# Leaky activation built whole in its bank, without the linear mix matrix, in an attention and two-MLP kernel

**Trace summary.** One profiled execution on the slowest core, in us unless ns is written; L12 is line 12 of the kernel. 1 busy time (PEld: TensorE's weight loads), 2 busy tenths in 40 slices (PEclk: granted clock), 3 DMA queues, 4 the chain that ended last, 5 costly groups with the idle time before them and its releaser, 6 DMA issues.

```text
span 1294.8 us, 19643 instructions
## 1 busy us (share of the span) xinstructions
PE 1282.9 (99%) x5642; PEld 1053.8 (81%) x5642; DVE 980.0 (76%) x1733; ACT 909.6 (70%) x1579; POOL 415.4 (32%) x322
## 2 busy tenths in 40 slices
PE   8999999999999999999999999999999999999998
PEld 6778888888888888888888888888888888888886
DVE  7897777877868778677777786776877768778765
ACT  4966777777677777776677767777776767777765
POOL 5835315043152240531513405225043151340400
PEclk8999999999999999999999999999999999999999
DMA  9000000000000010000000100000000000000000
GB/s 380 20 17 25 30 12 24 24 8 33 8 24 24 8 32 16 16 33 8 24 24 8 33 8 24 24 13 28 16 16 33 8 24 24 8 24 8 17 17 9
DMA packets 17935, 36.81 MB, mean 28 GB/s; under 512 B 3456, under 2 KB 3584, under 8 KB 17280
## 3 DMA queue, kind: packets, MB, share of 16 engines
q1 hardware_dynamic: 17632, 36.54, 8.4%
q10 hardware_dynamic: 288, 0.07, 0.0%
HBM read 30.22 MB, written 6.39 MB: 28 GB/s over the span
## 4 chain that ended last, share of the span: by engine, by line
PE 95%; DVE 2%; DMA 1%; ACT 0%; issue 0%; POOL 0%; SPq 0%; ACTq 0%; POOLq 0%
PE ps_y L860 14%; PE ps_y L856 14%; PE ps_y L857 14%; PE ps_h L856 13%; PE ps_h L857 13%; PE ps_h L860 13%; PE ps_x L856 2%; PE ps_x L860 2%; PE ps_x L857 2%; PE ps_s L856 2%; PE ps_s L857 2%; PE ps_s L860 2%; DMA kv_raw<-kvT 1%; DVE g_lo L755 0%; DVE a_lo L750 0%; DVE g_lo L765 0%
## 5 line engine op out<-in xcount | busy, mean ns | idle before, releaser
L755 DVE SCALAR_TENSOR_TENSOR g_lo<-ps_h,g_hi 128x512 fp32r<-128x512 f32 x384 | 262.2, 688 | 191.8 <-ACT g_hi L540 186.6
L386 POOL TENSOR_TENSOR s_sb<-s_sb,max_sb 128x512 f32<-128x512 f32 x138 | 178.5, 1331 | 679.3 <-DMA max_sb<-max_row 679.3
L544 ACT ACTIVATE g_full<-ps_h 128x512 f32<-128x512 f32 x384 | 229.6, 599 | 190.8 <-PE ps_h L860 180.2
L540 ACT ACTIVATE g_hi<-ps_h 128x512 fp32r<-128x512 f32 x384 | 226.2, 595 | 145.8 <-PE ps_h L860 145.2
L860 PE MATMUL ps_y<-g_lo,down_hi 128*128 128x512 f32 x768 | 299.5, 390 | 1.6 <-DVE g_lo L765 1.3
L856 PE MATMUL ps_y<-g_hi,down_hi 128*128 128x512 f32 x768 | 299.0, 389 | 0.1
L857 PE MATMUL ps_y<-g_hi,down_lo 128*128 128x512 f32 x768 | 298.8, 389 | 0.0
L765 DVE TENSOR_TENSOR g_lo<-g_full,g_hi 128x512 fp32r<-128x512 f32 x384 | 265.7, 698 | 42.5 <-ACT g_hi L548 35.9
L860 PEld LDWEIGHTS ps_y<-g_lo,down_hi 128*128 128x128 f32 x768 | 144.2, 188 | 33.4 <-DVE g_lo L765 2.8
L856 PEld LDWEIGHTS ps_y<-g_hi,down_hi 128*128 128x128 f32 x768 | 144.2, 188 | 30.9 <-issue 0.8
L398 POOL TENSOR_TENSOR exp_sum<-exp_sum,s_sb 128x512 f32<-128x512 f32 x92 | 140.4, 1526 | 89.3 <-ACT s_sb L513 88.7
(11 more groups left out here) (171 smaller groups left out, 1715.5 us busy)
## 6 DMA issues: line engine op xcount, KB each, us to landing
kv_raw<-kvT SPq DMA_DIRECT2D x12, 512.0 KB, 7.0
inv_sb<-inv_row SPq DMA_DIRECT2D x24, 256.0 KB, 3.0
outT<-out_sb SPq DMA_DIRECT2D x24, 256.0 KB, 2.0
q_raw<-qT SPq DMA_DIRECT2D x23, 256.0 KB, 2.7
max_sb<-max_row SPq DMA_DIRECT2D x23, 256.0 KB, 3.1
w_raw<-w_out SPq DMA_DIRECT2D x1, 1024.0 KB, 8.5
g_full<-w_in1T SPq DMA_DIRECT2D x1, 1024.0 KB, 10.5
w_raw<-w_in SPq DMA_DIRECT2D x1, 1024.0 KB, 12.5
```

The source lines that it names most:

```text
L386: nc.gpsimd.tensor_tensor(s_sb[:, c, :], s_sb[:, c, :], max_sb[:], ALU.subtract).then_inc(diff_done, 1)
L540: nc.scalar.activation(g_hi[:, f % RING, :], ps_h[:, f % RING, :], ACT.Relu).then_inc(act_done, 1)
L544: nc.scalar.activation(g_full[:, f % RING, :], ps_h[:, f % RING, :], ACT.Gelu_apprx_sigmoid).then_inc(act_done, 1)
L755: nc.vector.scalar_tensor_tensor(g_lo[:, f % RING, :], ps_h[:, f % RING, :], 0.0, f32(g_hi[:, f % RING, :]), ALU.max, ALU.subtract).then_i ...
```

**Starting point.**

| What | Value |
|---|---|
| median of 3 runs | 1296.01 us (1295.91 to 1296.17) |
| the profiled execution, its own time | 1296.63 us |
| the profiled execution, span | 1294.8 us |
| PE busy (share of the span) | 1282.9 us (99%) |
| PEld busy | 1053.8 us (81%) |
| DVE busy | 980.0 us (76%) |
| ACT busy | 909.6 us (70%) |
| POOL busy | 415.4 us (32%) |
| mean granted TensorE clock | 0.997 |
| chain that ended last, share of PE | 95% |

**Computes.**

```python
kv_pool = kv.reshape(B, H // r, r, W // r, r, C).mean(axis=(2, 4))      # r = 4
k = v = kv_pool.reshape(B, -1, C) @ w_sr
s = (q @ k.transpose(0, 2, 1)) / sqrt(C)
a = exp(s - s.max(-1)); a /= a.sum(-1) + 1e-09
x = a @ v                                                               # (12288, 128)
h = x @ w_in;  g = maximum(h, 0) + alpha * minimum(h, 0);  x = g @ w_out        # first MLP
h = x @ w_in2; g = h * (1 / (1 + exp(-1.702 * h)));        out = g @ w_out2     # second MLP
```

**Patch.** The mix matrix and its passes go. The leaky activation is built whole in the bank: ScalarE writes slope times h into `bent`, VectorE writes the maximum of h and `bent` back into the bank, ScalarE rounds it to `g_hi`, and VectorE subtracts for `g_lo`. The bank's columns of w_in1 are turned in sign and the rows of w_out1 scaled so that this also holds for slopes above 1. Gelu is written into its own bank, and all 16 of its roundings are made by ScalarE. The low parts of the exponentials, and the high parts of three of six, go from VectorE and ScalarE to GpSimd. The rounding of the queries goes from VectorE to ScalarE. The side work stands at other chunks; the first three ups of the second MLP stand ahead of the scores in every tile, high passes first. The load of the Exp table stands behind the first leaky operations of the next tile. At the start the 16 products for the mix are replaced by six matmuls whose result isn't used. The spread of the maximum is issued ahead of that of the inverse.

The diff, cut:

```diff
-    EXP_AT = {7: 0, 9: 1, 10: 2, 12: 3, 13: 4, 15: 5}
-    LO_AT = {8: 0, 10: 1, 11: 2, 13: 3, 14: 4}
-    ATTEND_AT = {11: 0, 13: 1, 14: 2}
+    EXP_AT = {3: 0, 4: 1, 6: 2, 7: 3, 9: 4, 10: 5}
+    ATTEND_AT = {9: 0, 11: 1, 13: 2}
+    HI_ON_POOL = (0, 2, 4)
     QUERIES_AT = 6
-    SCORES_AT = {2: 0, 4: 1, 5: 2, 7: 3, 8: 4, 10: 5}
+    SCORES_AT = {0: 0, 1: 1, 3: 2, 4: 3, 5: 4, 7: 5}
     ATTENDED_AT = 4
-    SUMS_AT = (5, 6, 7)
-    MAX_AT = (11, 12, 13)
+    SUMS_AT = (11, 12, 13)
+    MAX_AT = (8, 9, 10)
 
     FIRST_EXP_AT = {9: 0, 10: 1, 11: 2, 12: 3, 13: 4, 14: 5}
-    FIRST_LO_AT = {10: 0, 11: 1, 12: 2, 13: 3, 14: 4}
     FIRST_ATTEND_AT = {13: 0, 14: 1, 15: 2}
-    FIRST_SUMS_AT = 6
-    FIRST_MAX_AT = 3
+    FIRST_SUMS_AT = (7, 8)
+    FIRST_MAX_AT = (3, 4)
     FIRST_QUERIES_AT = 8
 
     W2_HI_AT = {3: 3, 4: 4, 5: 5, 6: 6, 7: 7}
     WARM_UP = 18
-    CAST_ON_ACT = (1, 3, 5, 7, 9, 11, 13, 15)
+    KEEP_WARM = 6
...
-        w_in1T_sb = g_full[:].rearrange("p r n -> p (r n)")
+
+        bent = sign_row[:].rearrange("p (r n) -> p r n", r=RING)
...
+            def sign_columns(i):
+                nc.gpsimd.tensor_tensor(w_raw[0][:, piece(i)], w_raw[0][:, piece(i)], sign_row[:, piece(i)],
+                                        ALU.mult).then_inc(up0_signed, 1)
...
+            def weights_hi(b, c):
+                pool.wait_ge(exp_done, b * KC + (KC + c + 1))
+                if c >= A_RING:
+                    pool.wait_ge(attended, b * KC + (KC + c - A_RING + 1))
+                nc.gpsimd.tensor_tensor(a_hi[:, c % A_RING, :], s_sb[:, c, :],
+                                        f32(ones[:, 0:1]).broadcast_to([P, TOK]), ALU.mult).then_inc(pool_hi_made, 1)
+
+            def weights_lo(b, c):
+
+                if on_pool(b, c):
+                    weights_hi(b, c)
+                    pool.wait_ge(pool_hi_made, hi_on_pool(b, c))
+                else:
+                    pool.wait_ge(a_hi_made, hi_on_act(b, c))
+                nc.gpsimd.tensor_tensor(a_lo[:, c % A_RING, :], s_sb[:, c, :], f32(a_hi[:, c % A_RING, :]),
+                                        ALU.subtract).then_inc(a_split, 1)
+
+            def add_exponentials(b, c):
+
+                pool.wait_ge(exp_done, b * KC + (KC + c + 1))
+                if c > 1:
+                    pool.wait_ge(exp_sum_done, b * (KC - 1) + (c - 1))
+                elif not first(b):
+
+                    pool.wait_ge(sum_steps, b * STEPS + 1)
+                nc.gpsimd.tensor_tensor(exp_sum[:], (s_sb[:, 0, :] if c == 1 else exp_sum[:]), s_sb[:, c, :],
+                                        ALU.add).then_inc(exp_sum_done, 1)
+
+            def split_and_sum(b):
+                weights_lo(b, 0)
+                weights_lo(b, 1)
+                add_exponentials(b, 1)
+                weights_lo(b, 2)
+                weights_lo(b, 3)
+                if isinstance(b, int):
+                    add_exponentials(b, 2)
+                else:
+                    queries_lo(b + 2)
+                weights_lo(b, 4)
+                weights_lo(b, 5)
+                for c in range(3 if isinstance(b, int) else 2, KC):
+                    add_exponentials(b, c)
...
-            def first_scaled(j):
-
-                if j == 0:
-                    act.wait_ge(alpha_in, DMA)
-                    act.wait_ge(down0_weighed, 1)
-                nc.scalar.activation(w_raw[1][:, cols(j)], w_raw[1][:, cols(j)], ACT.Copy,
-                                     scale=alpha_sb[:, j:j + 1]).then_inc(down0_begun, 1)
-
-            def relu_hi(t, f):
+            def store_signs():
+                act.wait_ge(sign_made, 1)
+                act.dma_start(sign_rows, signs[:]).then_inc(sign_stored, DMA)
+
+            def bend(t, f):
                 act.wait_ge(up_done, t * UPS + (f + 1))
-                nc.scalar.activation(g_hi[:, f % RING, :], ps_h[:, f % RING, :], ACT.Relu).then_inc(act_done, 1)
+                nc.scalar.activation(bent[:, f % RING, :], ps_h[:, f % RING, :], ACT.Copy,
+                                     scale=slope[:, f:f + 1]).then_inc(bent_made, 1)
+
+            def begin_bend(t):
+                bend(t, 0)
+                bend(t, 1)
+                leaky_hi(t, 0)
+                bend(t, 2)
+                leaky_hi(t, 1)
+
+            def leaky_hi(t, f):
+                act.wait_ge(leaky_done, t * CH + (f + 1))
+                nc.scalar.copy(g_hi[:, f % RING, :], ps_h[:, f % RING, :]).then_inc(act_done, 1)
 
             def gelu(t, f):
                 act.wait_ge(up_done, t * UPS + (CH + f + 1))
-                nc.scalar.activation(g_full[:, f % RING, :], ps_h[:, f % RING, :],
+                nc.scalar.activation(ps_h[:, f % RING, :], ps_h[:, f % RING, :],
                                      ACT.Gelu_apprx_sigmoid).then_inc(act_done, 1)
-                if f in CAST_ON_ACT:
-                    act.wait_ge(act_done, t * UPS + (CH + f + 1))
-                    nc.scalar.copy(g_hi[:, f % RING, :], g_full[:, f % RING, :]).then_inc(act_cast, 1)
+
+            def gelu_hi(t, f):
+                act.wait_ge(act_done, t * UPS + (CH + f + 1))
+                nc.scalar.copy(g_hi[:, f % RING, :], ps_h[:, f % RING, :]).then_inc(act_cast, 1)
...
                 for f in range(LAG, CH):
-                    relu_hi(t, f)
+                    bend(t, f)
+                    leaky_hi(t, f - 1)
                     if attend and f in exp_at:
                         exponentials(t, exp_at[f])
-                        exponentials_hi(t, exp_at[f])
-                    if first(t) and f == FIRST_QUERIES_AT:
-                        first_queries_hi(2)
+                        if not on_pool(t, exp_at[f]):
+                            exponentials_hi(t, exp_at[f])
+                    if score and f == (FIRST_QUERIES_AT if first(t) else QUERIES_AT):
+                        queries_hi(t + 1)
                     if first(t) and f in W2_HI_AT:
                         second_hi(W2_HI_AT[f])
+                leaky_hi(t, CH - 1)
                 nc.scalar.activation(warm_out[:], warm[:], ACT.Gelu_apprx_sigmoid)
...
+                    gelu_hi(t, f)
                 if attend:
+                    begin_bend(t + 1)
                     nc.scalar.activation(warm_out[:], warm[:], ACT.Exp)
-                    for f in range(LAG):
-                        relu_hi(t + 1, f)
...
-            def relu_lo(t, f):
+            def leaky(t, f):
+                dve.wait_ge(bent_made, t * CH + (f + 1))
+                nc.vector.tensor_tensor(ps_h[:, f % RING, :], ps_h[:, f % RING, :], bent[:, f % RING, :],
+                                        ALU.max).then_inc(leaky_done, 1)
+
+            def leaky_lo(t, f):
                 dve.wait_ge(act_done, t * UPS + (f + 1))
-                nc.vector.scalar_tensor_tensor(g_lo[:, f % RING, :], ps_h[:, f % RING, :], 0.0,
-                                               f32(g_hi[:, f % RING, :]), ALU.max, ALU.subtract).then_inc(g_split, 1)
-
-            def gelu_parts(t, f):
-                if f in CAST_ON_ACT:
-                    dve.wait_ge(act_cast, t * CASTS_ACT + (casts_before(f, True) + 1))
-                else:
-                    dve.wait_ge(act_done, t * UPS + (CH + f + 1))
-                    nc.vector.tensor_copy(g_hi[:, f % RING, :], g_full[:, f % RING, :]).then_inc(dve_cast, 1)
-                    dve.wait_ge(dve_cast, t * CASTS_DVE + (casts_before(f, False) + 1))
-                nc.vector.tensor_tensor(g_lo[:, f % RING, :], g_full[:, f % RING, :], f32(g_hi[:, f % RING, :]),
+                nc.vector.tensor_tensor(g_lo[:, f % RING, :], ps_h[:, f % RING, :], f32(g_hi[:, f % RING, :]),
+                                        ALU.subtract).then_inc(g_split, 1)
+
+            def gelu_lo(t, f):
+                dve.wait_ge(act_cast, t * CH + (f + 1))
+                nc.vector.tensor_tensor(g_lo[:, f % RING, :], ps_h[:, f % RING, :], f32(g_hi[:, f % RING, :]),
                                         ALU.subtract).then_inc(g_split, 1)
 
             def attended_lo(u):
@@ -772,35 +829,26 @@
             def divide(t):
                 dve.wait_ge(y_complete, t * 2 + 1)
                 dve.wait_ge(inv_in, t * DMA + DMA)
-                if first(t) or last(t):
-                    nc.vector.tensor_tensor(y_hi[:], ps_y1[:], inv_sb[:], ALU.mult).then_inc(y_hi_made, 1)
+                nc.vector.tensor_tensor(y_hi[:], ps_y1[:], inv_sb[:], ALU.mult).then_inc(y_hi_made, 1)
                 nc.vector.tensor_tensor(y_full[:], ps_y1[:], inv_sb[:], ALU.mult).then_inc(y_made, 1)
+                dve.wait_ge(y_hi_made, t + 1)
                 dve.wait_ge(y_made, t + 1)
-                if not (first(t) or last(t)):
-                    nc.vector.tensor_copy(y_hi[:], y_full[:]).then_inc(y_hi_made, 1)
-                dve.wait_ge(y_hi_made, t + 1)
                 nc.vector.tensor_tensor(y_lo[:], y_full[:], f32(y_hi[:]), ALU.subtract).then_inc(y_split, 1)
...
                 for f in range(LAG, CH):
```

(196 more changed lines are left out.)

30 lines of the change are left out of this document (2 added, 28 removed).

**Effect.**

| | before | after |
|---|---|---|
| median, us | 1296.09 (4 runs, 1295.91 to 1296.2) | 1412.98 (4 runs, 1412.05 to 1413.1) |
| ratio | 1 | 1.09 (95% interval 1.0887 to 1.0913) |
| span of the profiled execution, us | 1294.8 | 1410.2 |
| one steady tile, us | 52.45 | 57.47 |

The kernel became 117 us slower. The prediction had the direction; the time lies 51 us above the top of its range. Where it went, read from the spacing of the table loads on ScalarE (two a tile): 6.8 us up to the first Gelu phase, 2.1 us in the next period, 20 x 5.02 = 100.5 us in twenty steady tiles, 7.3 us in the last two whole periods, and 1.3 us less at the end; in sum 115.4 us, the difference of the spans.

What follows compares the result with a forecast made beforehand. The prediction took TensorE to bound the steady tile; -0.7 + 1.4 + 1.2 = +1.9 us a tile, over 22 tiles +42 us, less a little for overlap, gave 1333 us, 8 in 10 between 1300 and 1362.

Steps and rivals of the forecast that it cites:

- the price of the leaky phase: Leaky phase of each steady tile: TensorE waits expected at 0.5 to 2 us, entered in the sum as 1.2 us.
- two passes of 0.69 us: Leaky phase: VectorE needs 1.38 us a chunk against TensorE's 1.36 us, so it can't catch up before the attention passes.
- a late start of 1.2 to 1.7 us: Leaky phase: the moved 1.28 us table load makes ScalarE late for the output copy and chunk 3.
- the lag of three chunks: Leaky phase: a buffer between TensorE and the later steps, said to leave roughly 1.1 us.
- The Gelu phase: Scores beginning ahead of the second MLP's chunks: TensorE waits entered in the sum as 1.4 us a tile.
- two scores standing side by side around one bank: Scores 0 and 1 share a bank, so TensorE waits 0.8 us for ScalarE's copy between them.
- ScalarE being behind: At the next two scores, ScalarE's Gelu, rounding and copy in turn cost 0.4 to 0.9 us more.
- The three mix passes: Removed from TensorE's path in each of 24 tiles: a gain of 0.68 us a tile, 16 us in all.
- The exponentials split by GpSimd: Attention side work: the split was said to come in time, as the exponentials start earlier; no cost entered.
- The start: Beginning of the kernel: its time was said to change by under 3 us either way.
- The sum of 42 us: All steady tiles: -0.7 + 1.4 + 1.2 = +1.9 us a tile, over 22 tiles.
- trimmed to 37 us: Whole kernel: a little taken off the 42 us because waits overlap, giving the forecast of 1333 us.

**Why the prediction had the right side and too small a size.**

**Main cause: ScalarE's second pass in the leaky phase.** The changed kernel took 1412.98 us against 1296.09 us. With ScalarE's multiplication by the slope left out and VectorE's two passes kept, it took 1327.07 us, and TensorE's waits in the leaky phase fell from 3.5 us a tile to none. So 86 of the 117 us hang on this one pass. In the trace of a steady tile ScalarE works from 565.4 us to the end of the rounding that starts at 583.1 us with a single pause of 0.38 us: for each of eleven chunks 0.58 us for the slope pass and 0.47 us for the rounding, with six exponentials, three of their roundings, the queries' rounding and the copy of the output among them, 17.7 us. TensorE's work for those chunks is 11 x 1.36 us and two attention products of 0.68 us, 16.3 us. No run put this side work at other chunks, so how much of the waits the same pass would cost with the exponentials spread wider stays open.

**The step that failed: the price of the leaky phase, 1.2 us a tile, measured 3.5 us.** The prediction argued from VectorE, whose two passes of 0.69 us make 1.38 us against TensorE's 1.36 us, and took ScalarE's share to be a late start of 1.2 to 1.7 us, mostly hidden by the lag of three chunks. ScalarE's own second pass for each chunk stood in no term; it was put at nothing without a reason. In its place the runs showed:
- VectorE was not the limit. Its back-to-back passes start 0.60 us apart, less than their length of 0.69 us, so it keeps up; with its maximum left out the kernel still took 1401.48 us.
- ScalarE's late start and its pace add up, and the lag did not hide the late start. With the load of the Exp table put back ahead of the first leaky operations ScalarE began chunk 3 0.7 us late instead of 1.7 us, and the kernel took 1389.05 us, 23.9 us less, which is 1.0 us a steady tile; waits of 2.4 us a tile were left.
- The slope pass is also the longest of ScalarE's passes out of the bank, 0.70 us against 0.59 us, since its scale is read from a value per partition; with one constant it took 606 ns, and the kernel 1393.36 us, 19.6 us less. The Trainium skill states this in "ScalarE: Activation LUTs", section "What ACT_TABLE_LOAD costs": each pointer operand of this kind adds about 93 ns. The traces agree, with 90 ns.

**The Gelu phase: 1.4 us a tile forecast, 1.9 to 2.05 us measured.** The size was a quarter to a third too low, and the reason held only in part. The forecast put 0.8 us on two scores standing side by side around one bank and the rest on ScalarE being behind. The trace has 0.89 us at the first of these and the rest at the later scores. But that wait was no cause of the time by itself: with the scores moved apart the kernel took 1413.55 us, no change, since the wait went from one score to the next. ScalarE has 1.1 us of Gelu and rounding for each of three chunks that are ready at once, and the copies of the scores stand in its queue behind them. With half of the roundings back on VectorE and the scores apart, TensorE's waits for these copies fell from 28.5 to 5.6 us in all. That kernel took 1433.36 us all the same, since VectorE then fell behind at the end of the phase: by 0.3 to 0.4 us of waits on TensorE in ten tiles, and by 1.4 us in 14 tiles in which a small instruction of VectorE started within a subtraction of GpSimd and took 1.2 us for 0.16 us. So the backlog's part in the waits is shown, its worth in time is not.

**What held.** The three mix passes were worth 0.68 us a tile, 16 us in all: without the slope pass a tile took 53.66 us, which is before's 52.45 us less 0.68 us plus the 1.87 us of the Gelu phase. The exponentials split by GpSimd came in time in the steady tiles: over the whole run TensorE waited for GpSimd's parts of them once, 1.0 us, in the first tile.

**The start: under 3 us forecast, 6.8 us measured** up to the first Gelu phase. The trace shows the leaky waits in the first tile as well, and in it a start that comes 1.2 us late for the first split on GpSimd. Without the slope pass the stretch was 2.6 us shorter; the other 4.2 us were not taken apart.

**The cut at the end.** The sum of 42 us was trimmed to 37 us "as waits overlap". The measured terms of a tile, 3.5 + 2.05 - 0.68 us, account for 4.9 of its 5.02 us without any overlap; the trim was not justified.

**What to carry to other kernels.**

Before adding a pass to an engine that is 70% busy, add up its work in the stretch where its side work also stands, by the spacing of starts, and compare with the limiting engine's time for that stretch; the average over the program (here 83% after the change) hides a stretch without a pause. A late start and a slow pace add up against the same buffer lag: here a start 1.0 us earlier gave back 1.0 us, and waits of 2.4 us a tile were left. Where a wait is for a copy in the queue of a loaded engine, moving the request only moves the wait: the queue ahead of it must get shorter, and the engine that takes the work over must be added up just the same, with what its later end will run into.

**What the runs showed of the hardware that I had not expected.**

- A per-partition scale makes ScalarE's 128x512 pass out of PSUM 696 ns for 606 ns with a constant.
- VectorE's rounding of a 128x512 tile takes 422 ns out of SBUF in the kernel before (128x512 `g_hi<-g_full`) and 674 ns out of PSUM in the run with half of the roundings on VectorE. The Trainium skill, "VectorE: DVE Perf Modes", section "Why PSUM operands drop a tier", says that an operand in PSUM takes the faster fp32 mode away; the traces agree with 422 against 674 ns.
- VectorE's passes with an operand in PSUM start 0.60 us apart (582.32, 582.91, 583.51 us) though each is shown as 0.68 to 0.69 us long: the length of one overstates what a row of them costs, by about 15% here.
- A VectorE instruction on 32x16 elements, 0.16 us long as a rule, took 1.14 to 1.29 us when it started during a 128x512 subtraction of GpSimd, and ended 0.02 to 0.03 us after that one (14 tiles of the run with half of the roundings on VectorE).
- After a wait, TensorE's next pass starts 0.33 to 0.34 us later, before the spacing is back at 0.23 us (594.54, 594.88 and 595.11 us). So a wait costs TensorE more than its bracket shows: for a bracket of 0.23 us the start comes 0.39 us late by the spacing, and the next pass another 0.11 us.
